# Moving two weight scales on VectorE, and the order of a layer norm and a burst of global scores

### Which function is being tuned?

```python
out_g = sm(q_g @ k_all.T * scale) @ v_all                 # global rows see all keys
a_l = sm(concat(s_lg, where(|i - j| <= 32, s_ll, -1e9)))  # local rows: a window and the globals
x = concat(out_g, a_l @ concat(v_g, v_l))                 # (4, 544, 512)
xn = (x - mu) / sqrt(var + 1e-6) * g_ln
x = x + maximum(xn @ w_ch1, 0) @ w_ch2                    # 512 -> 2048 -> 512
h = maximum(x @ w_in, 0)                                  # 512 -> 1024
out = (h * sigmoid(conv3(h))) @ w_out
```

### Which lines change?

Weight tile 0 is scaled at step 6 instead of 7, and tile 1 at step 11 instead of 9. GpSimd makes tile 1's low part only after two tiles of rows are normalised. At a step that has both, VectorE normalises rows ahead of a burst's maximum, and the transposes of normalised rows (and their copies) go ahead of the burst's. Step 11 is the second burst's and also that of tiles of rows 0 and 1.

```diff
 def extras(s):
     found = []
+    if s in LN_AT:
+        found.append(("LN", LN_AT[s]))
     if s - 1 in BURST_AT:
         found.append(("G0", BURST_AT[s - 1]))
     if s - 2 in BURST_AT:
         found.append(("G1", BURST_AT[s - 2]))
-    if s in LN_AT:
-        found.append(("LN", LN_AT[s]))
...
-W_STEP = ([7, 9, 13, 14, 15, 17, 18, 19] + [U0 + 47 + 2 * j for j in range(8)]
+W_STEP = ([6, 11, 13, 14, 15, 17, 18, 19] + [U0 + 47 + 2 * j for j in range(8)]
...
-                if s in BURST_AT:
-                    global_max(BURST_AT[s])
                 for t in range(TILES):
                     if s == ln_step(t) - 1 - (t in (1, GT)):
                         ln_rows(t)
+                if s in BURST_AT:
+                    global_max(BURST_AT[s])
...
             def weights_lo(j):
                 at = j if j < 2 * HALF else j - 2 * HALF
+                if j == 1:
+                    pool.wait_ge(lnn_ok, 2)
                 pool.wait_ge(whi_ok, j + 1)
```

### What does the profiler show before the change?

One profiled execution on the slowest core, in us unless ns is written; L12 is line 12 of the kernel. 1 busy time (PEld: TensorE's weight loads), 2 busy tenths in 40 slices (PEclk: granted clock), 3 DMA queues, 4 the chain that ended last, 5 costly groups with the idle time before them and its releaser, 6 DMA issues.

```text
span 710.5 us, 14229 instructions
## 1 busy us (share of the span) xinstructions
PE 685.8 (97%) x5913; PEld 591.5 (83%) x5914; DVE 313.6 (44%) x808; ACT 234.1 (33%) x514; POOL 132.3 (19%) x90
## 2 busy tenths in 40 slices
PE   7769999999999999999999999999999999999997
PEld 3546878787878899989999988888889999999997
DVE  3678635443544344111222222132276666666663
ACT  4545543334343233221232311111043334233333
POOL 0033300000000014221324310202022222222222
PEclk9979999999999999999999999999999999999999
DMA  9589555344511226417147953335423213031011
GB/s 319 218 346 372 200 184 190 137 153 169 182 61 34 91 75 188 139 60 220 61 107 203 255 142 94 119 131 183 126 89 111 71 33 120 2 102 50 1 51 51
DMA packets 84417, 96.60 MB, mean 136 GB/s; under 512 B 11904, under 2 KB 66432, under 8 KB 84352
## 3 DMA queue, kind: packets, MB, share of 16 engines
q1 hardware_dynamic: 83264, 92.52, 40.0%
q10 hardware_dynamic: 1088, 3.15, 1.3%
HBM read 66.04 MB, written 29.62 MB: 135 GB/s over the span
## 4 chain that ended last, share of the span: by engine, by line
PE 91%; DVE 3%; issue 2%; ACT 2%; DMA 2%; SPq 0%; POOL 0%; ACTq 0%; DVEq 0%
PE u_ps L600 39%; PE y_ps L600 27%; PE s_ps L600 16%; PE t_ps L646 5%; PE o_ps L600 3%; DMA two<-in_kq 2%; DVE w_raw L917 1%; ACT e_sb L1014 1%; DVE bst L885 0%; DVE conv_h L952 0%; POOL hb L1180 0%; PE u_ps L646 0%; DVE gated L959 0%; ACT probs L1036 0%; SPq L437 0%
## 5 line engine op out<-in xcount | busy, mean ns | idle before, releaser
L935 DVE SCALAR_TENSOR_TENSOR hb<-u_ps,hb 128x384 fp32r<-128x384 f32 (+1 forms) x48 | 28.9, 602 | 177.0 <-ACT hb L1080 177.0
L600 PE MATMUL u_ps<-xc,w_hi 128*128 128x438 f32 x320 | 89.8, 362 | 0.0
L600 PE MATMUL u_ps<-xn,w_hi 128*128 128x256 f32 x448 | 85.4, 288 | 0.0
L952 DVE SCALAR_TENSOR_TENSOR conv_h<-relu_h,conv_sb,conv_h 128x436 f32<-128x436 f32 x80 | 82.2, 1028 | 2.8
L1080 ACT ACTIVATE hb<-u_ps 128x384 fp32r<-128x384 f32 (+1 forms) x48 | 25.3, 527 | 176.4 <-PE u_ps L600 176.4
L1180 POOL TENSOR_TENSOR hb<-gated,hb 128x436 fp32r<-128x436 f32 x40 | 47.9, 1199 | 156.4 <-ACT hb L1110 156.4
L1165 POOL TENSOR_TENSOR w_lo<-w_raw,w_hi 128x1024 fp32r<-128x1024 f32 x22 | 52.5, 2386 | 126.8 <-ACT w_hi L1070 126.8
L600 PEld LDWEIGHTS u_ps<-xn,w_hi 128*128 128x128 f32 x448 | 70.8, 190 | 6.1 <-issue 3.3
L600 PE MATMUL u_ps<-xb,w_hi 128*128 128x384 f32 (+1 forms) x256 | 72.2, 363 | 0.0
L600 PE MATMUL u_ps<-xn,w_lo 128*128 128x256 f32 x224 | 63.2, 282 | 0.0
L600 PEld LDWEIGHTS u_ps<-xc,w_hi 128*128 128x128 f32 x320 | 60.2, 189 | 3.2
(11 more groups left out here) (110 smaller groups left out, 1257.8 us busy)
## 6 DMA issues: line engine op xcount, KB each, us to landing
vv<-in_vx SPq DMA_DIRECT2D x16, 1040.0 KB, 8.9
two<-in_kq SPq DMA_DIRECT2D x15, 656.0 KB, 6.2
w_raw<-in_wall SPq DMA_DIRECT2D x18, 512.0 KB, 3.7
y_parts<-yT SPq DMA_DIRECT2D x16, 512.0 KB, 3.9
xn_parts<-xn SPq DMA_DIRECT2D x14, 512.0 KB, 3.7
xb<-xn_parts SPq DMA_DIRECT2D x14, 512.0 KB, 6.8
y_first<-y_sb SPq DMA_DIRECT2D x17, 256.0 KB, 3.7
yl<-y_first SPq DMA_DIRECT2D x17, 256.0 KB, 4.2
```

Of the source, the lines that this page charges most:

```text
L600: return nc.tensor.matmul(out, lhsT, rhs, start=start, stop=stop)
L935: v.scalar_tensor_tensor(out=lo, in0=u_ps[n % 2][:, 0:width], scalar=0.0, in1=hi.bitcast(f32), op0=ALU.max, op1=ALU.subtract).then_inc(hlo ...
L952: v.scalar_tensor_tensor(out=cv, in0=h[:, n:CN + n], scalar=conv_sb[:, f, n:n + 1], in1=cv, op0=ALU.mult, op1=ALU.add).then_inc(cv_ok, 1)
```

### How fast was the old version?

| what | before |
|---|---|
| median of 3 runs | 712.15 us |
| the profiled execution's own time, and its span | 712.39 us, 710.5 us |
| busy share: TensorE, VectorE, ScalarE, GpSimd | 97%, 44%, 33%, 19% |
| TensorE in the first three of 40 slices (17.76 us each), tenths | 7, 7, 6 |
| granted TensorE clock in them, tenths | 9, 9, 7 |

### Did it help?

About level: a run takes 0.17% more time than it did.

The changed kernel takes 712.54 us in the median (710.98 to 713.40, 12 runs), the kernel before 711.98 us beside it (710.31 to 712.52, 12 runs): a ratio of 1.0017, 95% interval 1.0009 to 1.0024. (A ratio with an interval is taken over all runs; it is not the quotient of the two medians, which here is 1.0008.) It is a little slower, by 0.56 us in the medians; 1.9 us faster was forecast.

The account below looks back on a forecast made before the run. The prediction took TensorE to bound most of the kernel, but a VectorE chain before the first up-projection; rows about 3.7 us earlier, part given back, left 1.9 us off 712.15: 710.2 us, range 708.2 to 712.3.

Parts of the forecast that it names:

- from there TensorE is nearly always busy, so the gain should last: From the first up-projection, at 52.24 us before the change, the gain carries through; likeliest 1.9 us off 712.15.
- the scales were in the chain: Before the first up-projection, two weight scales (0.67 and 2.72 us) leave the VectorE chain TensorE waits for.
- the read-out of head pair 7: In VectorE's chain before the first up-projection: expected some 2.9 us earlier once the scales leave.
- The epsilon addition: On VectorE, 0.90 us beside GpSimd's second subtraction; expected perhaps 0.2, as that subtraction now follows the normalised rows.
- what the early order gives back: Rows (1.00 us) and the deviation wait precede the burst's maximum: exponentials gain about 1.6 us; scale and conversion moves also cost.
- the next probability transpose: TensorE's, at 48.43 us before: follows VectorE's low part, 1 us earlier, up to 3 if shorter idling spares slow matmuls.
- The feared way to slower: Weight 1's conversion and subtraction behind the burst hold ScalarE's exponentials and a load; up-projection 1 waits; 1.5 us lost, 713.7.

Follow-up runs that it names:

- the first three experiments: The change without its late order (711.27 us); the late order alone in the kernel before (713.54 us); the two scales alone moved in the kernel before (708.95 us).

### Why was the prediction wrong?

**The main cause.** Moving the two scales alone gains 3.0 us in the medians (708.95 against 711.99 us; the ratio of 0.9970, with an interval of 0.9957 to 0.9983, puts it at 2.1 us, between 1.2 and 3.1), and the new order spends it. What the order costs at steps 32 and 48 was isolated: put alone into the kernel before it costs 1.55 us (713.54 us, ratio 1.0029, 1.0017 to 1.0041), and taken out of the changed kernel it gives back 1.27 us (712.54 to 711.27). The rest of the new order, in the first batch, took 2.3 us in the medians (708.95 to 711.27 us); the intervals of the two ratios overlap. Part of that goes with the clock: with the scales alone 5 of 12 runs had a mean granted clock of 0.990 or less, with the early order 9 of 12, and among runs on the same side of 0.990 the difference is 1.65 us (709.70 to 711.35) below and 0.7 us (708.61 to 709.32) above. That -3.0, +2.3 and +1.3 us add up to the measured +0.56 us is no check, as each term starts where the one before ends; the cost of the late steps, measured twice, is one. Of the 2.5 us between the forecast and the outcome the late steps are about half, and the smaller gain in the first batch (0.7 us for 1.9) is the other.

**The step that failed: "from there TensorE is nearly always busy, so the gain should last".** The prediction read the change at the first batch alone and put its cost in later steps at nothing. But `extras`, the function that orders the transposes, does so at all steps, and a burst meets a normalised tile again at steps 32 and 48. There TensorE has nothing else to do, and all transposes share one PSUM bank, so whichever set goes first has its reader exposed. A burst's set is read by one copy on ScalarE, and TensorE waits 0.82 us for it. A normalised tile's set is read by a cast on ScalarE and then a 0.69 us subtraction on VectorE, and TensorE waits 1.57 us. In the two traces the changed kernel's lead of 1.27 us falls to 0.51 and then to -0.26 at just these steps. A stretch where TensorE is always busy carries a gain through only if the change leaves it alone; a wait that is added there comes in full.

**Right: the scales were in the chain.** The forecast that the read-out of head pair 7 comes some 2.9 us earlier and the normalised rows about 3.7 held: the statistics behind the read-out began at 35.39 us for 38.25, the rows at 38.61 for 42.20. Some 0.5 us of it was there before the first operation that the change moved (VectorE's row maxima at 23.95 us for 24.48). The epsilon addition was put at 0.2 us and took 0.17 (0.90 before).

**Right in kind, mis-sized: what the early order gives back.** The prediction saw that the maximum would go behind the normalised rows, and that the next probability transpose would follow a low part on VectorE instead of a copy. It estimated that transpose 1 us earlier, and it came 1.15 us earlier; it then raised the gain to 1.9 us, in the hope that a shorter idle time would spare TensorE matmuls at the lower clock. In the traces that did not come: from 28 to 62 us the granted clock was 0.85 before and 0.80 after. The profiled executions show 1.28 us at the first MLP, and with the late order undone the median gained 0.7 us over the kernel before. The transpose's wait grew from 0.74 to 1.56 us, which is the same 0.8 us of extra reader as at the two late steps. The wait of 1.15 us for the reciprocal deviation plus the two rows delayed the maximum (39.53 us, against 37.18 with the scales alone); but the scales with VectorE's new order and the old transposes took 709.32 us against 712.25 (ratio 0.9968), no worse than the scales alone, though the one execution of it that was profiled (711.25 us) lost 2.1 us of their lead. So what VectorE's order costs by itself is not shown. With the transposes' early order and VectorE's old one it was 710.34 us (0.9974), and with both 711.27 us (0.9987). How these add up stays open: the differences are of the size by which runs of one kernel differ (710.73 us above a mean granted clock of 0.990, 712.36 at or below it).

**The feared way to slower was another.** The conversion of weight tile 1, now behind the burst, was to hold ScalarE's next exponentials. The scales alone put it there as well (step 11), and that kernel has the lowest median of all, 708.95 us. GpSimd's new wait for two normalised tiles held nothing in the trace of the change: its subtraction began at 44.91 us, right behind ScalarE's conversion (to 44.77), when the rows had been normalised since 39.61.

The Trainium skill, Perfetto Trace Analysis, section Matmuls under Optimizing Tensor Performance, advises that independent groups rotate through different PSUM banks, so that reading one overlaps filling the next. The traces agree as far as they go: with two banks, before step 15, the second set of a pair followed without that wait, and with one bank it waited 0.82 or 1.57 us, by its predecessor's reader.

### What carries over to other kernels?

A change to an ordering function acts at every step that calls it: list all of them, and price each in its own stretch, before you price the one that it was made for. Where two producers share one buffer, the first one's reader is what the second waits for, so put first the one with the shorter reading (one copy of 0.59 us, not a cast and a subtraction). When two edits come together, time each alone: here one was worth 2 to 3 us, and the other took all of it back.

### What did the runs show of the hardware that was not expected?

VectorE's scale of 128x512 values took 2.72 us beside a GpSimd subtraction and 0.68 us without; the addition on 128x4 values took 0.90 and 0.17 us. The Trainium skill, SBUF — State Buffer, section SBUF: two separate sides, says that VectorE and GpSimd share one port pair under an exclusive lock, and that the loser waits for the whole instruction; the rows agree, as the scale began at 34.75 us, 0.2 us after GpSimd's subtraction (34.56), and ended at 37.47, 0.55 us after it (36.92).

TensorE's granted clock falls to the lower of its levels, 1.2 GHz, for parts of the stretch from 30 to 60 us, and not equally long in each execution; in two of the seven that were profiled it was also below full in the first 15 us (0.89 and 0.90). Windows of the changed kernel, with TensorE's, its weight loads', VectorE's, ScalarE's and GpSimd's busy time, then the granted clock (1.00 is full), the DMA engines' share and GB/s; the last line is the kernel before:

```profile
38.00:44.00 6.00, 2.81 (x40) 1.79 (x40) 4.12 (x15) 3.30 (x9) 0.57 (x1) 0.67 1.03 379
44.00:52.00 8.00, 6.23 (x102) 5.19 (x103) 4.30 (x15) 4.80 (x10) 4.34 (x2) 0.61 1.04 391
...
28.00:62.00 34.00, 24.84 (x489) 19.13 (x490) 24.38 (x85) 16.35 (x37) 12.56 (x6) 0.80 0.86 311
...
28.00:62.00 34.00, 22.84 (x479) 17.31 (x480) 26.39 (x80) 15.82 (x34) 11.26 (x6) 0.85 0.75 279
```

In the changed kernel TensorE was idle for 2.97 and 1.80 us between 35 and 42 us, and behind the second of these, at 41.67 us, four transposes take 1.12 us instead of 0.66. Over the 29 runs of the kernel before that stood beside the first three experiments, the 13 with a mean granted clock of 0.990 or less have a median of 712.36 us, the other 16 one of 710.73. Runs of one kernel so differ by 1.6 us, more than most of the effects here, and the trace of one execution gives a mechanism more surely than a size.
